# Handover between two MoE layers: padding, residual rows, matmuls of zeros and gates reordered

**Profile.** One profiled execution on the slowest core, in us unless ns is written; L12 is line 12 of the kernel. 1 busy time (PEld: TensorE's weight loads), 2 busy tenths in 40 slices (PEclk: granted clock), 3 DMA queues, 4 the chain that ended last, 5 costly groups with the idle time before them and its releaser, 6 DMA issues.

```text
span 661.7 us, 15544 instructions
## 1 busy us (share of the span) xinstructions
PE 622.9 (94%) x4919; PEld 584.4 (88%) x4920; DVE 429.1 (65%) x929; ACT 313.6 (47%) x526; POOL 179.7 (27%) x218
## 2 busy tenths in 40 slices
PE   7999999999459999999999999995989999999997
PEld 6888888888359999999999999994989999999997
DVE  6887998989538484756565665745655556447752
ACT  3576677776223444343434343432643535436640
POOL 8322225434540013313131415054211010111111
PEclk9999999999769999999999999997999999999999
DMA  9999968651237072736252645512577455465610
GB/s 154 148 201 205 212 125 170 144 116 57 91 132 257 7 272 66 253 95 218 76 211 75 230 142 167 205 57 96 164 269 233 137 192 168 142 236 179 207 37 25
DMA packets 145114, 102.08 MB, mean 154 GB/s; under 512 B 106319, under 2 KB 135994, under 8 KB 145072
## 3 DMA queue, kind: packets, MB, share of 16 engines
q1 hardware_dynamic: 137904, 88.81, 50.1%
q0 software_dynamic: 7168, 12.73, 5.3%
HBM read 80.26 MB, written 30.68 MB: 168 GB/s over the span
## 4 chain that ended last, share of the span: by engine, by line
PE 79%; DVE 10%; issue 5%; DMA 3%; ACT 1%; POOL 1%; SPq 1%; DVEq 0%; POOLq 0%
PE bank_a L1084 7%; PE bank_a L1085 7%; PE bank_a L1086 7%; PE banks_y L1095 4%; PE banks_y L1094 4%; PE banks_y L1093 4%; PE bank_b L870 2%; PE bank_b L1084 2%; PE banks_y L948 2%; PE bank_b L1085 2%; PE bank_b L1086 2%; PE banks_y L940 2%; PE banks_s L927 2%; PE banks_s L1106 2%; PE bank_b L1093 2%
## 5 line engine op out<-in xcount | busy, mean ns | idle before, releaser
L1555 DVE TENSOR_TENSOR w_lo<-raw_w,w_hi 128x768 fp32r<-128x768 f32 x128 | 115.0, 951 | 32.7 <-ACT w_hi L1243 32.7
L1243 ACT ACTIVATE w_hi<-raw_w 128x768 fp32r<-128x768 f32 x128 | 99.1, 836 | 9.9 <-issue 9.9
L1084 PE MATMUL bank_a<-x_hi,w_hi 128*128 128x384 f32 (+2 forms) x288 | 97.7, 339 | 1.7 <-DVE x_lo L1892 0.7
L1085 PE MATMUL bank_a<-x_lo,w_hi 128*128 128x384 f32 (+2 forms) x288 | 95.4, 331 | 0.0
L1086 PE MATMUL bank_a<-x_hi,w_lo 128*128 128x384 f32 (+2 forms) x288 | 95.3, 331 | 0.0
L748 POOL DMA_INDIRECT sorted_rows<-row_send,slot_idx x32 | 34.0, 1062 | 186.0 <-DVE slot_idx L1881 178.5
L758 POOL DMA_INDIRECT out<-row_send,out_idx x24 | 24.4, 1016 | 167.3 <-DVE row_send L1950 154.0
L1084 PEld LDWEIGHTS bank_a<-x_hi,w_hi 128*128 128x128 f32 x288 | 54.1, 188 | 6.8 <-issue 4.1
L1452 ACT ACTIVATE h_hi<-bank_a 128x384 fp32r<-128x384 f32 (+1 forms) x48 | 21.6, 450 | 72.5 <-PE bank_a L1086 72.5
L1085 PEld LDWEIGHTS bank_a<-x_lo,w_hi 128*128 128x128 f32 x288 | 54.2, 188 | 0.6
L1086 PEld LDWEIGHTS bank_a<-x_hi,w_lo 128*128 128x128 f32 x288 | 54.1, 188 | 0.7
(11 more groups left out here) (299 smaller groups left out, 1530.5 us busy)
## 6 DMA issues: line engine op xcount, KB each, us to landing
raw_w<-in_moe_w SPq DMA_DIRECT2D x30, 1536.0 KB, 7.4
sorted_rows<-pad_row SPq DMA_DIRECT2D x9, 582.0 KB, 3.9
raw_f<-in_f_logit SPq DMA_DIRECT2D x32, 144.0 KB
raw_k<-in_k SPq DMA_DIRECT2D x32, 144.0 KB, 3.9
raw_q<-in_q SPq DMA_DIRECT2D x32, 144.0 KB, 4.3
raw_v<-in_v SPq DMA_DIRECT2D x32, 144.0 KB, 3.7
xs<-sorted_rows SPq DMA_DIRECT2D x10, 388.0 KB, 3.8
xs<-sorted_rows SPq DMA_DIRECT2D x6, 582.0 KB, 4.5
```

The lines of the kernel that those rows point to most:

```text
L1084: pe.matmul(bank, hi, x_hi[:, kd, 0:size], start=(kd == 0), stop=False)
L1085: pe.matmul(bank, hi, x_lo[:, kd, 0:size], start=False, stop=False)
L1243: act.activation(w_hi[:, sl, :], raw_w[:, sl, :], ACT.Copy).then_inc(w_split_hi, 1)
L1555: dve.tensor_tensor(w_lo[:, sl, :], raw_w[:, sl, :], w_hi[:, sl, :].bitcast(F32), ALU.subtract).then_inc(w_split_lo, 1)
```

**Starting point.**

- median of 3 runs: 664.01 us (663.56 to 666.5)
- profiled execution: 663.45 us, span 661.7 us
- TensorE (PE) busy: 622.9 us, 94% of the span
- VectorE (DVE) busy: 429.1 us, 65%
- ScalarE (ACT) busy: 313.6 us, 47%
- GpSimd (POOL) busy: 179.7 us, 27%
- mean granted TensorE clock: 0.975

**Task.**

```python
def reference(q, k, v, f_logit, moe, moe2):
    # attention: batch 4, heads 8, 768 steps, head_dim 48
    f = 1.0 / (1.0 + np.exp(-f_logit))
    for t in range(S):
        state = f[:, :, t, :, None] * state + np.einsum('bhd,bhe->bhde', k[:, :, t], v[:, :, t])
        y[:, :, t] = np.einsum('bhd,bhde->bhe', q[:, :, t], state)
    x = y.transpose(0, 2, 1, 3).reshape(3072, 384)
    # MoE 1: x [3072, 384], 8 experts, w1 [8, 384, 1024], w2 [8, 1024, 384], f32
    logits = normalized(x) @ normalized(expert_emb).T / tau
    out[mask_e] = gate_w[mask_e, None] * (np.maximum(x[mask_e] @ w1[e], 0.0) @ w2[e])
    # MoE 2: only rows with x @ w_skip > 0; the others pass unchanged
    logits = xc @ w_gate
    out[do_compute] = xc + gate_w * (np.maximum(xc @ w1[e], 0.0) @ w2[e])
```

**Modification.** Five edits. SyncE issues the padding of the second expert of layer 2 together with the first expert's, ahead of the loop. The complete rows of unit 0 are loaded straight into `resid`, after ScalarE's copy of `xs` into it; ScalarE no longer waits for the reload, and VectorE waits for it before it uses `resid`. TensorE multiplies zeros by ones 16 times into the first bank of unit 0, behind the late ranks; this adds nothing to the values. VectorE computes the gates (`make_gates`) behind the `placed` matrices of the late rows, no longer ahead of their slots, and updates `next_slot` last.

```diff
@@ sync
                 pad(0)
+                if m == 1:
+                    pad(1)
...
                 sp.sem_inc(f["residual"], 1)
-                sp.wait_ge(f["xt"], KD)
-                sp.wait_ge(pads_in[1], 16)
+                sp.wait_ge(pads_in[1], 32)
+                sp.wait_ge(f["residual"], 2)
                 for k in range(MIXED_SLOTS):
                     sp.wait_ge(row_sent[k], rows_there)
                 settle(sp)
-                sp.dma_start(xs[:], rows_at(0, 3)).then_inc(rows_again, 16)
+                sp.dma_start(resid[:], rows_at(0, 3)).then_inc(rows_again, 16)
...
                             load_w1(1, e_next)
-                            pad(e_next)
+                            with sp.If(e > 0):
+                                pad(e_next)
@@ tensor
                     rank(g, last + 1, MIXED_SLOTS, ps_rank_u, ps_count_u)
+                    settle(pe)
+                    for i in range(16):
+                        pe.matmul(ps_take[0][:, 0:SLOTS * P], zeros[:], ones[:].rearrange("p (o x) -> p o x", o=1).to_broadcast((P, SLOTS, P)),
+                                  start=False, stop=False, skip_group_check=True)
@@ scalar
                         if kf == 3:
                             act.wait_ge(s["row"], SLOTS * u + 3)
-                            act.wait_ge(rows_again, 16)
                             act.activation(resid[:], xs[:], ACT.Copy).then_inc(s["residual"], 1)
@@ vector
+            def make_gates(ch, u):
+
                 nt = MIXED_SLOTS
                 total = cols[:, 2, 0:nt]
-                dve.wait_ge(g["exp"], u + 1)
+                dve.wait_ge(gs[1]["exp"], u + 1)
                 ch.link(dve.tensor_reduce(total, expd[:, 0:nt, :], AX.X, ALU.add))
                 ch.link(dve.tensor_scalar(total, total, 1e-9, None, ALU.add))
                 ch.link(dve.reciprocal(row_send[:, :, GATE], total))
...
+            def place_late(ch, u):
+
+                g = gs[1]
+                nt = MIXED_SLOTS
+                dve.wait_ge(g["onehot"], u + 1)
+                dve.wait_ge(g["rank"], u + 1)
+                ch.link(dve.tensor_tensor(slot_e[:, 0:nt, :], ps_rank_u, next_slot[:].to_broadcast((P, nt, E)), ALU.add))
+                ch.link(dve.tensor_tensor(slot_e[:, 0:nt, :], slot_e[:, 0:nt, :], onehot_b[:, 0:nt, :], ALU.mult))
+                ch.link(dve.tensor_reduce(cols[:, 3, 0:nt], slot_e[:, 0:nt, :], AX.X, ALU.add))
+                for slot in range(nt):
+                    dve.tensor_scalar(placed[:, slot, :], position[:], cols[:, 3, slot:slot + 1], None, ALU.is_equal).then_inc(late_placed, 1)
+                make_gates(ch, u)
+                dve.tensor_scalar(slot_idx[:, 0:nt], cols[:, 3, 0:nt], BIG, None, ALU.add).then_inc(g["slot"], 1)
+                ch.link(dve.tensor_tensor(next_slot[:, 0, :], next_slot[:, 0, :], ps_count_u[:, 0, :], ALU.add))
...
                     pick_rows(ch, last)
-                    place_rows(ch, last, rows_first=False)
-                    for slot in range(MIXED_SLOTS):
-                        dve.tensor_scalar(placed[:, slot, :], position[:], cols[:, 3, slot:slot + 1], None, ALU.is_equal).then_inc(late_placed, 1)
+                    place_late(ch, last)
                     make_plan(ch, 1)
...
                     dve.wait_ge(s["residual"], u + 2)
+                    dve.wait_ge(rows_again, 16)
```

More of the change, by code:

```diff
@@ L1861, in keep_mixed @@
                 ch.link(dve.tensor_copy(kept[0:HB, SLOTS, :], more))
-            def place_rows(ch, u, rows_first=True):
-                g = gs[1]
+            def make_gates(ch, u):
                 nt = MIXED_SLOTS
                 total = cols[:, 2, 0:nt]
-                dve.wait_ge(g["exp"], u + 1)
+                dve.wait_ge(gs[1]["exp"], u + 1)
                 ch.link(dve.tensor_reduce(total, expd[:, 0:nt, :], AX.X, ALU.add))
@@ L1872, in place_rows @@
                 ch.link(dve.reciprocal(row_send[:, :, GATE], total))
-                if rows_first:
-                    dve.wait_ge(fs[0]["row"], MIXED_SLOTS * u + 7)
+            def place_late(ch, u):
[11 more added lines that the diff above has]
+                ch.link(dve.tensor_tensor(next_slot[:, 0, :], next_slot[:, 0, :], ps_count_u[:, 0, :], ALU.add))
+            def place_rows(ch, u):
+                g = gs[1]
+                nt = MIXED_SLOTS
+                make_gates(ch, u)
+                dve.wait_ge(fs[0]["row"], MIXED_SLOTS * u + 7)
                 dve.wait_ge(g["onehot"], u + 1)
```

**Effect.** Slower: a run takes 0.69% more time than it did.

The changed kernel is 0.7% slower. Its median is 669.6 us (668.05 to 671.02, 6 runs) against 665.17 us for the kernel before in the same comparison (6 runs): ratio 1.0069, 95% interval 1.005 to 1.0089. That is outside the range of 660.8 to 668.5 us. The profiled execution took 669.5 us (663.45 before), its span 667.8 us (661.7 before). The profiled execution of before was one of its faster ones, so the spans differ by 6.1 us and the medians by 4.4 us.

A forecast was written before the change was run, and what follows sets the result against it. TensorE was taken to bound the handover from the first MoE layer to the second, except for two holes. A 1.0 us gain in the first and 1.5 us cost in the second gave 664.0 - 1.0 + 1.5 = 664.5 us, range 660.8 to 668.5.

The forecast's parts named there:

- second hole: TensorE's 1.97 us wait for the rows of unit 1 in the second MoE layer; the change was to cost about 1.5 us.
- The time of the rows: Handover from unit 0 to unit 1: rows of unit 1 issued near 479.5 us, landing about 484.5 instead of 482.3.
- The worry that the split of W1 would have no slack: At the handover to unit 1: with W1 issued near 477.3 us, its split gets no slack; no separate size.
- The first hole: After the late ranks, between the MoE layers: 6.29 us without a matmul on TensorE, put down to issue, not a wait.
- the gain of 1 us: After the late ranks: zeros may hold the clock up for some 14 late matmuls, 2.1 us, of which 1 us counted.
- The caution that a gap of 3 us or more would remain: After the late ranks: despite 2.6 us of zeros, 3 us or more stays idle and the clock may fall there.
- it no longer holds back the rows of unit 1: At TensorE's 1.97 us wait: the second expert's padding stops delaying the rows of unit 1; no separate size.
- No real change: Whole kernel: both effects happen once, so a time within 0.5% is likeliest; chance 0.62.
- slower by over 0.5%: Whole kernel: the changed kernel takes over 0.5% longer; chance 0.23.
- net of +0.5 us: Whole kernel: 1.0 us gained after the late ranks, 1.5 us lost at the rows of unit 1, 664.0 to 664.5.
- My own strongest case for a gain: Both idle stretches: full clock, late matmuls 2 us earlier, rows in time; 2.1 + 2 + 1.7 = 5.8 us, 658.2 us.

**Why the prediction was wrong.**

**The main cause.** The changed kernel took 669.6 us against 665.17, because SyncE waits at the wrong place. The direct load into `resid` may start only after ScalarE's copy, and SyncE waits for that copy ahead of every later issue. That wait holds back W1, the first weights of the next expert, 1.5 MB (476.83 us instead of 470.02), and with it the rows of unit 1 (480.56 us instead of 478.67). The rows land at 486.11 us instead of 482.3, and TensorE idles 5.88 us instead of 1.67; in that idle time its granted clock falls to half, which costs 2.25 us more. With the old reload put back and all the rest of the change kept, the kernel took 661.44 us, ratio 0.9953; with the wait and the load only moved behind W1 it took 663.96 us, ratio 0.9995; with that part alone added to the kernel before it took 673.12 us, ratio 1.0136. The whole change has 1.0069. So the load's traffic and VectorE's wait for it are not the cause: both were still there when the wait was moved.

**The mechanism of the second hole: right in direction, sized at a quarter.** The forecast had SyncE's wait, W1 near 477.3 us and the rows of unit 1 queued behind W1, at a cost of 1.5 us. The trace has 4.20 us from unit 0's start up to the transposes of unit 1's rows and 2.25 us behind them, 6.45 us. Two terms failed:

- *The time of the rows.* I allowed 2.2 us of SyncE's code between the two issues (477.3 to 479.5). It took 3.73 us (476.83 to 480.56), and 3.73 us again in a kernel whose wait was filled with matmuls of zeros (479.25 to 482.98): SyncE finishes the iteration, loads the next expert's values and branches. From the first issue to the landing I allowed 5.0 us, and it took 5.55. Together the rows landed at 486.11 us and not at 484.5, 3.8 us later than before. My own landing times made 2.2 us, of which I counted 1.5 without a reason for the rest. The transfer itself is slower behind W1: from the last issue of the rows to the landing it took 4.95 us, where the kernel before, with W1 landed, needed 3.01 us. The Trainium skill, "DMA: Bandwidth & Descriptors", section "Two DMAs through the same engine are not ordered", says that within one queue of one DMA engine descriptors start in order. The trace fits that: ScalarE's wait for W1 ended at 483.58 us, ahead of the landing of the rows.
- *The clock.* The forecast had no term for it in the second hole. A wait of 5.88 us took the granted clock from 1.0 to 0.5 near 485 us, and it stayed there until about 491.6 us, so that the transposes and the last products of unit 0 took 7.76 us instead of 5.51. With the wait filled by 30 matmuls of zeros the clock stayed at 1.0 and the same work took 5.52 us. The time of that kernel, 669.62 us, was no lower, as its trace lost as much elsewhere (unit 0 started 2.43 us later); so the 2.25 us rest on the traces.

The worry that the split of W1 would have no slack was unfounded in the trace of the changed kernel: ScalarE began it at 483.58 us and ended at 486.62, before the transposes had anything for it (it starts on them at 487.15 us, after 0.53 us idle).

**The first hole: the gain of 1 us was not there.** I had expected 1 us from the zeros, which were to hold up the clock. In the trace of the changed kernel unit 0 starts 0.39 us earlier. But in the traces of two kernels with the same program on TensorE, one with the rows of unit 0 loaded into `xs` as before and one with the direct load moved behind W1, it starts 0.63 and 0.65 us later than before. Timed, the zeros and the late gates bring nothing: with the early padding alone the kernel took 661.67 us (0.9954), with padding and late gates 662.03 us (0.996), with padding, late gates and zeros 661.44 us (0.9953). The caution that a gap of 3 us or more would remain (3.89 us) and that the clock might fall in it was right. It did fall, only later. It came back 0.6 us earlier than before in the changed kernel, and 1.3 and 1.5 us later in those two.

**The padding.** That it no longer holds back the rows of unit 1 was right, but I netted it into one term with the wait and so never saw how large both were. Alone it gains 0.46%, about 3 us. The trace shows 1.9 us of that, TensorE's wait for the rows, which is gone; where the rest comes from is open.

**The outcome.** "No real change" was likeliest in the forecast and slower by over 0.5% had 0.23. The forecast's net of +0.5 us hid larger terms: measured each alone, the direct load with its wait adds 13.6 thousandths and the padding takes 4.6 away. They do not simply add up either, to 9.0 where the whole change has 6.9, most likely because the early padding also removes the wait for the second padding, which with the direct load alone holds the rows of unit 1 back from 478.67 to 485.89 us. My own strongest case for a gain, 658.2 us, lay below the lower end of my range, 660.8.

**What to carry to other kernels.**

SyncE issues its DMAs in program order, and so each of its waits is a wait for all that stands behind it. Before such a wait is added, list the issues behind it up to the next wait, and add the engine's loop code between them: here 2.5 us from the load to W1 and 3.7 us from W1 to the rows. A wait of TensorE that grows should be priced with the clock behind it: here 4.2 us of lateness became 6.45 us.

**What the hardware showed that I had not expected.**

Filler that ended 3.9 us before the late matmuls moved the stretch of half clock and did not remove it. The clock's fall and return and the start of unit 0, in us from the start of the late ranks (each fall and return is worked out from windows of half a microsecond, each row is one trace of one kernel):

```
                               late matmuls   clock falls   clock back   unit 0
before                              6.6            1.0          11.3      13.7
direct load alone                   7.0            3.7          10.6      13.6
padding alone                       6.6            0.9          11.1      13.7
late gates, no zeros                6.6            2.2          12.4      14.2
changed kernel (zeros)              6.9            7.3          10.7      13.4
old reload (zeros)                  6.8            5.8          12.6      14.4
load later (zeros)                  6.9            6.0          12.8      14.6
```

Late gates, no zeros: early padding, gates behind the placed matrices, reload as before. Old reload: the changed kernel with unit 0's rows loaded into `xs` again. Load later: the changed kernel with the wait and the load moved behind W1. TensorE's program is the same in the last three rows, and they still differ by up to 2.1 us in the clock and 1.2 us in unit 0.

With 2.76 us of zeros the clock falls 5.8 to 7.3 us after the ranks and not 0.9 to 3.7. But it then falls at about the time when the late matmuls begin and mostly comes back no earlier. Unit 0 starts after 13.4 to 14.6 us with zeros and 13.6 to 14.2 us without.

The start of the late matmuls depends on none of the edits meant to move it. It comes 6.6 to 7.0 us after the ranks, whether the placed matrices begin at 456.86 us or at 455.29, and whether TensorE idles (6.29 us) or works for 2.76 us of that time. The profile gives that idle time to issue. TensorE's program ends one loop there, enters the next and jumps over the bodies of the units; what in it takes the time was not tried. The kernel with the 30 added matmuls, whose unit bodies are longer, needed 8.6 us. One trail stands in the traces: between 446 and 464 us the DMA queue that brings instructions (q8) moves three packets of 0.02 MB, in the kernel before in the microseconds from 455, 456 and 461, in the kernel with the 30 added matmuls in those from 455, 458 and 463. For which engine they are, and whether it waits for them, is not shown.
